# Routing rows turned by VectorE through DRAM instead of by TensorE, with a new order in the first expert tile

**Trace summary.** How to read it: one execution, slowest core, us unless ns; L and a number is a source line. 1 busy time by engine, 2 the same in 40 slices (tenths; PEclk the granted TensorE clock), 3 DMA queues, 4 the chain that set the end, 5 groups by cost and what they waited for, 6 DMA issues and landing times.

```text
span 1387.1 us, 24159 instructions
## 1 busy us (share of the span) xinstructions
PE 1361.0 (98%) x8336; PEld 1214.2 (88%) x8336; DVE 937.6 (68%) x1874; ACT 738.6 (53%) x1576; POOL 397.7 (29%) x348
## 2 busy tenths in 40 slices
PE   7999999999999999999999999999989999999997
PEld 5888888888888888888888888989778998998996
DVE  8996788887688888668888866677334424533431
ACT  6876576665667676666667665665022312421320
POOL 4422253533244353224444332322101001001001
PEclk9999999999999999999999999999989999999999
DMA  9629021221002222101122000402532322431101
GB/s 237 174 73 299 1 67 35 75 52 49 2 24 52 52 56 46 50 1 49 42 52 60 1 24 1 118 1 84 142 106 95 107 58 96 151 109 61 48 24 37
DMA packets 152012, 97.52 MB, mean 70 GB/s; under 512 B 112952, under 2 KB 137272, under 8 KB 151616
## 3 DMA queue, kind: packets, MB, share of 16 engines
q1 hardware_dynamic: 145904, 76.84, 21.3%
q0 software_dynamic: 5824, 18.92, 3.7%
q10 hardware_dynamic: 144, 0.07, 0.0%
HBM read 76.88 MB, written 28.39 MB: 76 GB/s over the span
## 4 chain that ended last, share of the span: by engine, by line
PE 93%; DVE 3%; ACT 1%; DMA 1%; issue 1%; SPq 0%; POOL 0%; POOLq 0%; DVEq 0%
PE ps L622 23%; PE ps L623 23%; PE ps L624 23%; PE ps L817 15%; PE ps L716 2%; PE ps L738 1%; PE ps L722 1%; PE ps L837 1%; PE ps L836 1%; PE ps L727 1%; PE ps L758 1%; PE ps L708 1%; PE ps L679 0%; DMA xq<-scratch 0%; DMA q_sb<-q 0%
## 5 line engine op out<-in xcount | busy, mean ns | idle before, releaser
L1554 POOL TENSOR_TENSOR g_lo<-gs,g_hi 128x384 fp32r<-128x384 f32 x191 | 196.6, 1029 | 563.5 <-ACT g_hi L902 563.3
L622 PE MATMUL ps<-x_hi,wi_hi 128*128 128x384 f32 x768 | 277.7, 362 | 0.0
L623 PE MATMUL ps<-x_lo,wi_hi 128*128 128x384 f32 x768 | 260.1, 339 | 0.0
L624 PE MATMUL ps<-x_hi,wi_lo 128*128 128x384 f32 x768 | 260.0, 339 | 0.0
L890 ACT ACTIVATE usq<-ps 128x384 f32<-128x384 f32 x192 | 94.0, 490 | 279.9 <-PE ps L624 277.7
L623 PE MATMUL ps<-wo_lo,g_hi 128*128 128x512 f32 x570 | 226.8, 398 | 0.0
L622 PE MATMUL ps<-wo_hi,g_hi 128*128 128x512 f32 x570 | 225.7, 396 | 0.0
L624 PE MATMUL ps<-wo_hi,g_lo 128*128 128x512 f32 x570 | 225.1, 395 | 0.0
L1082 DVE SCALAR_TENSOR_TENSOR gs<-gs,ps 128x384 f32<-128x384 f32 x192 | 105.7, 551 | 138.0 <-ACT gs L897 136.7
L1085 DVE TENSOR_TENSOR gs<-gs,usq 128x384 f32<-128x384 f32 x192 | 170.0, 885 | 0.0
L622 PEld LDWEIGHTS ps<-x_hi,wi_hi 128*128 128x128 f32 x768 | 144.4, 188 | 5.8 <-issue 0.2
(11 more groups left out here) (248 smaller groups left out, 2532.4 us busy)
## 6 DMA issues: line engine op xcount, KB each, us to landing
w_raw<-w SPq DMA_DIRECT2D x10, 2048.0 KB, 8.6
scratch<-pad_d SPq DMA_DIRECT2D x8, 1156.5 KB, 17.9
xq<-scratch SPq DMA_DIRECT2D x96, 96.0 KB, 2.5
v_sb<-v SPq DMA_DIRECT2D x60, 144.0 KB, 3.3
k_sb<-k SPq DMA_DIRECT2D x56, 144.0 KB, 3.2
q_sb<-q SPq DMA_DIRECT2D x56, 144.0 KB, 2.9
in_raw<-w_in SPq DMA_DIRECT2D x8, 512.0 KB, 5.3
out_raw<-w_out SPq DMA_DIRECT2D x8, 512.0 KB, 5.7
```

What stands on the lines that cost most here:

```text
L622: mm(out_, a_hi, b_hi, start=first, stop=False)
L623: mm(out_, a_hi, b_lo, start=False, stop=False)
L624: return mm(out_, a_lo, b_hi, start=False, stop=last)
L1554: G.tensor_tensor(g_lo[:, (s - 1) % 3], gs[:, (s - 1) % 2], g_hi[:, (s - 1) % 3].bitcast(F32), ALU.subtract).then_inc(glo_ready, 1)
```

**Old kernel.**

| what | value |
|---|---|
| median of 3 runs | 1388.88 us (1387.47 to 1391.05) |
| the profiled execution | 1388.99 us, span 1387.1 us, mean granted clock 0.994 |
| PE busy | 1361.0 us (98%) |
| DVE / ACT / POOL busy | 937.6 (68%) / 738.6 (53%) / 397.7 us (29%) |
| chain that ended last, by engine | PE 93%, DVE 3%, ACT 1%, DMA 1%, issue 1% |
| load of 2048 KB of expert weights, to landing | 8.6 us |
| load of 96 KB of rows (xq), to landing | 2.5 us |
| load of 144 KB of q, to landing | 2.9 us |

**Reference program.**

```python
q_s = exp(q - max(q, -1)); q_s /= sum(q_s, -1) + 1e-9      # 8 x 8 heads, 576 x 64
k_s = exp(k - max(k, 2)); k_s /= sum(k_s, 2) + 1e-9
x = q_s @ (k_s^T @ v)                                       # -> 4608 x 512
h = x @ w_in                                                # 512 -> 2048
y = (h - tanh(h)) @ w_out                                   # 2048 -> 512
logits = (y / |y|) @ (emb / |emb|)^T / tau                  # 8 experts
e = argmax(logits); gate = softmax(logits)[e]
out = gate * (relu(y @ w1[e]) @ w2[e])                      # 512 -> 1024 -> 512
```

**Modification.** In the eleven blocks routed while the dense layer runs, the rows y go to a DRAM tensor `y_d` in one store (768 KB), come back in groups of 128 rows, each as four quarters of the columns on 32 partitions (256 KB a group), and VectorE turns them into the PSUM bank where TensorE put them before. The columns are taken in the order i, c (every fourth), and the embeddings are permuted to match on the host. The last block still is turned by TensorE. g_hi and g_lo have two buffers instead of three, which makes room for `yq`. SyncE walks the same slots as the other engines and asks for q, k and v in the slot where their buffers come free. In the first tile VectorE's last two h splits lie inside the work on the table, four of the five scalings come ahead of the turning of tile 1's rows, the row loads come ahead of the second expert's weights, and `first` waits for t_lo chunk by chunk.

```diff
+    SP=(("load", -9),),                                  # EVENTS
...
-ROUTE = {0: ("squares",), 1: ("norms", "turn:0"), 2: ("pieces:0",), 3: ("logits:0",), 4: ("turn:1",), 5: ("pieces:1",),
+ROUTE = {0: ("squares", "store", "fetch:0"), 1: ("norms", "turn:0"), 2: ("pieces:0", "fetch:1"), 3: ("logits:0",), 4: ("turn:1",),
+         5: ("pieces:1", "fetch:2"), 6: ("logits:1",), 7: ("turn:2",), 8: ("pieces:2",), 9: ("logits:2", "choose"), 10: ("ranks",),
...
+ROUTE_TURN = 1, 4, 7
...
-    g_hi, g_lo = sb("g_hi", [P, 3, BLK], F32R), sb("g_lo", [P, 3, BLK], F32R)
+    g_hi, g_lo = sb("g_hi", [P, 2, BLK], F32R), sb("g_lo", [P, 2, BLK], F32R)
+    yq = sb("yq", [P, QUADS, SLICE], F32)
...
+        def route_part(what, j, g):                       # SyncE
+            if what == "store":
+                sp.wait_ge(y_copied, j * 3 + 6)
+                sp.wait_ge(yT_ready, j * 3 + 3)
+                sp.dma_start(y_d.rearrange("(g p) d -> p g d", p=P), yrow[:, :, 0:D]).then_inc(y_stored, 16)
+            elif what == "fetch":
+                if g == 0:
+                    sp.wait_ge(y_stored, j * 16 + 16)
+                else:
+                    sp.wait_ge(yT_ready, j * 3 + g + 3)
+                for a in range(QUADS):
+                    sp.dma_start(yq[a * QP:(a + 1) * QP],
+                                 y_d[g * P:(g + 1) * P, a * SLICE:(a + 1) * SLICE].rearrange("(t p) d -> p t d", p=QP)).then_inc(yq_in, 16)
...
-        sp.wait_ge(second_known, 1)
-        second_expert(load_w1, w1_ready)
         sp.wait_ge(tab_ready, 1)
...
         load_rows(entry(1, T_ROW, ROWS - TT), 1)
+        sp.wait_ge(second_known, 1)
+        second_expert(load_w1, w1_ready)
...
         def route_part(what, j, g):                       # TensorE
-            if what == "turn":
-                if g == 0:
-                    pe.wait_ge(ss_ready, j * 3 + 3)
-                else:
-                    pe.wait_ge(lg_copied, j * 3 + g)
-                rows_turned(j, g, C)
-            elif what == "logits":
+            if what == "logits":
...
-            if fc == 0:
-                pe.wait_ge(tlo_ready, DC * (n + 1))
             for dc in range(DC):
+                if fc == 0:
+                    pe.wait_ge(tlo_ready, DC * n + dc + 1)
...
-                act.wait_ge(l2_done, done(m, s, -4))
-                nc.scalar.copy(g_hi[:, (s - 1) % 3], gs[:, (s - 1) % 2]).then_inc(ghi_ready, 1)
+                act.wait_ge(l2_done, done(m, s, -3))
+                nc.scalar.copy(g_hi[:, (s - 1) % 2], gs[:, (s - 1) % 2]).then_inc(ghi_ready, 1)
...
+        def y_turned(j, g):                               # VectorE
+            if g == 0:
+                dve.wait_ge(ss_ready, j * 3 + 3)
+            dve.wait_ge(yq_in, j * (16 * QUADS * GPB) + 16 * QUADS * (g + 1))
+            V.transpose(C[:].rearrange("p (c t i) -> p c t i", c=DC, t=QUADS),
+                        yq[:].rearrange("p t (i c) -> p c t i", c=DC)).then_inc(yT_ready, 1)
...
             elementwise(m + (s + 2) // SUPER, (s + 2) % SUPER)
             at_ = route_at(m, s)
+            if at_ and at_[1] in ROUTE_TURN:
+                y_turned(at_[0], ROUTE_TURN.index(at_[1]))
...
-        for fc in range(5, FC2):
-            h_split(0, fc)
+        h_split(0, 5)
...
+        h_split(0, 6)
         link(V.tensor_reduce(tiles, g36, axis=AX.X, op=ALU.add))
...
         link(V.tensor_reduce(turns[:], picks[:], axis=AX.X, op=ALU.add))
-        scaled(0, 0)
+        h_split(0, 7)
...
-                if n > 0:
-                    scaled(n, 0)
-                scaled(n, 1)
+                ahead_ = 2 if n else GROUPS - 1
+                for i in range(ahead_):
+                    scaled(n, i)
                 if n + 1 < TILES:
                     with live(dve, n + 1):
                         rows_turned(n + 1)
-                for i in range(2, GROUPS):
+                for i in range(ahead_, GROUPS):
                     scaled(n, i)
```

More of the change, by code:

```diff
@@ L86 @@
         "k:0 q:0 k:1 q:1 k:2 q:2 k:3 q:3 v:0 v:1 v:2 v:3 wi:0 k:4 q:4 wi:1 wo:0 rest:0 v:4 wi:2 wo:1 q:5 k:5 "
-        "v:5 wi:3 q:6 k:6 wi:4 v:6 wo:2 q:7 k:7 v:7 wi:5 wo:3 wi:6 wo:4 wi:7 wo:5 wo:6 wo:7 q:8 k:8 v:8 q:9 "
-        "k:9 v:9"),
+        "v:5 wi:3 q:6 k:6 wi:4 v:6 wo:2 q:7 k:7 v:7 wi:5 wo:3 wi:6 wo:4 wi:7 wo:5 wo:6 wo:7"),
     PE=order(
@@ L126 @@
 ROUTE_STEPS = 8 + 6
-ROUTE = {0: ("squares",), 1: ("norms", "turn:0"), 2: ("pieces:0",), 3: ("logits:0",), 4: ("turn:1",), 5: ("pieces:1",),
-         6: ("logits:1",), 7: ("turn:2",), 8: ("pieces:2",), 9: ("logits:2", "choose"), 10: ("ranks",),
+ROUTE = {0: ("squares", "store", "fetch:0"), 1: ("norms", "turn:0"), 2: ("pieces:0", "fetch:1"), 3: ("logits:0",), 4: ("turn:1",),
+         5: ("pieces:1", "fetch:2"), 6: ("logits:1",), 7: ("turn:2",), 8: ("pieces:2",), 9: ("logits:2", "choose"), 10: ("ranks",),
          11: ("dest",), 12: ("scatter:0", "scatter:1"), 13: ("scatter:2",)}
 ROUTE_FIRST = 9, 11
+ROUTE_TURN = 1, 4, 7
 def constants():
@@ L315, in build @@
     tail_ps = A, Bk, y_ps[2]
+    y_d = nc.dram_tensor("y_d", [BLK, D], F32, kind="Internal").ap()
     scratch = nc.dram_tensor("scratch", [ROWS, ROW], F32, kind="Internal").ap()
@@ L338, in build @@
         sem(x) for x in ("oa_ready", "ob_ready", "xhi_a", "xhi_b", "xlo_a", "xlo_b"))
+    y_stored, yq_in = sem("y_stored"), sem("yq_in")
     h_ready, u_ready, s_ready, big_ready, poly_step, diff_done, poly_ready, g_ready = (
@@ L492, in load_unit @@
             sp.wait_ge(qTb_ready, u - 1)
+            hold(sp)
             load(q_sb[:, par], q_d, q_in, u, par)
             sp.wait_ge(kv_ready, u - 1)
+            hold(sp)
             load(k_sb[:, par], k_d, k_in, u, par)
@@ L537, in _, with part, slot @@
             sp.dma_start(scratch[REGION * e:REGION * e + TT, :], pad_d).then_inc(pads_stored, 16)
-        with sp.Fori(5, UNITS // 2) as i:
-            load_unit(i * 2, 0)
-            load_unit(i * 2 + 1, 1)
+        def part(what, u, hf, c, par, t):
+            load_unit(u, par)
+        def route_part(what, j, g):
+            if what == "store":
+                sp.wait_ge(y_copied, j * 3 + 6)
+                hold(sp)
+                sp.wait_ge(yT_ready, j * 3 + 3)
+                hold(sp)
+                sp.dma_start(y_d.rearrange("(g p) d -> p g d", p=P), yrow[:, :, 0:D]).then_inc(y_stored, 16)
[4 more added lines that the diff above has]
+                    sp.wait_ge(yT_ready, j * 3 + g + 3)
+                hold(sp)
+                for a in range(QUADS):
+                    sp.dma_start(yq[a * QP:(a + 1) * QP],
+                                 y_d[g * P:(g + 1) * P, a * SLICE:(a + 1) * SLICE].rearrange("(t p) d -> p t d", p=QP)).then_inc(yq_in, 16)
+        def slot(m, s):
+            attention("SP", m, s, part)
+            at_ = route_at(m, s)
+            if at_:
+                route(*at_, route_part)
         def load_w1(e):
@@ L547, in load_w2 @@
             sp.dma_start(w2_raw[:], w2[ds(e, 1)].rearrange("o (c p) n -> p (o c) n", p=P)).then_inc(raw_in[1], 16)
[L549 to L553, removed]
         def load_rows(row, j):
@@ L562, in load_rows, with first_w1, first_rows @@
             sp.dma_start(gd[0:REST, j, GROUPS - 1], scratch[ds(row + FULL, REST), D:ROW]).then_inc(gd_in[j], 16)
-        sp.wait_ge(h_ready, done(3, 2 * FC1 - 1))
-        sp.wait_ge(rows_stored, 16 * GPB * (NBLK - 2))
-        load_rows(sp.value_load(e_row[0:1, 0:1], min_val=0, max_val=ROWS - TT), 0)
+        known = []
+        def first_w1():
+            sp.wait_ge(qTb_ready, UNITS)
+            sp.wait_ge(kv_ready, UNITS)
+            sp.wait_ge(first_known, 1)
+            known.append(sp.value_load(e_first[0:1, 0:1], min_val=0, max_val=E - 1))
+            load_w1(known[0])
+        def first_rows():
+            sp.wait_ge(h_ready, done(3, 2 * FC1 - 1))
+            sp.wait_ge(rows_stored, 16 * GPB * (NBLK - 2))
+            load_rows(sp.value_load(e_row[0:1, 0:1], min_val=0, max_val=ROWS - TT), 0)
+        walk(sp, slot, {EARLY + 1: first_w1, 33: first_rows})
+        e0 = known[0]
         sp.wait_ge(h_ready, NCH + PRIME)
@@ L649, in second_product @@
                     t = slice(g * P, (g + 1) * P)
-                    mm(y_ps[g], g_hi[:, s % 3, t], wo_hi[:, c], start=False, stop=False)
-                    mm(y_ps[g], g_hi[:, s % 3, t], wo_lo[:, c], start=False, stop=False)
+                    mm(y_ps[g], g_hi[:, s % 2, t], wo_hi[:, c], start=False, stop=False)
+                    mm(y_ps[g], g_hi[:, s % 2, t], wo_lo[:, c], start=False, stop=False)
                 pe.wait_ge(glo_ready, done(m, s))
@@ L654, in second_product @@
                     t = slice(g * P, (g + 1) * P)
-                    last = mm(y_ps[g], g_lo[:, s % 3, t], wo_hi[:, c], start=False, stop=c == FC1 - 1)
+                    last = mm(y_ps[g], g_lo[:, s % 2, t], wo_hi[:, c], start=False, stop=c == FC1 - 1)
                 last.then_inc(l2_done, 1)
@@ L663, in second_product @@
                 t = slice(g * P, (g + 1) * P)
```

(15 more changed lines are left out.)

**Effect.** The edit saved 0.77% of the run time.

The kernel takes 1379.38 us (median of 4 runs, 1378.17 to 1379.63) against 1389.97 us before on the same chip: ratio 0.9923, 95% interval 0.9905 to 0.9942. That is 10.6 us less, where 24.3 us had been forecast.

The account below looks back on a forecast made before the run. TensorE was taken to bound the kernel, busy 1361.0 of 1387.1 us. From 1388.9 us, minus 14.5 (transposes), minus 10.8 (first expert tile), plus 1 (not hidden) gave 1364.6 us, range 1360.5 to 1371.

Parts of the forecast that it names:

- TensorE saves 14 us by the transposes: Eleven routed blocks of the dense layer: 33 transpose groups at 0.44 us each leave TensorE's queue, 14.5 us saved.
- the first tile, 10.8 us: First expert tile: TensorE's 9.0 us wait for the scaling and 1.8 us of low clock behind it go.
- stay hidden, apart from about 1 us in all: Eleven routed blocks: VectorE's transposes and the DRAM trip were to cost TensorE only about 1 us in all.
- well ahead of TensorE's need: VectorE, busy 68% of the span, was said to run its element work early enough to hide the transposes.
- its deadline: Routed blocks: fetched rows should land about when VectorE first used the turned rows, 360.31 us, give or take 1 us.
- that chain: Routed blocks: VectorE and ScalarE stand in order behind a late round trip; TensorE runs out of g, about 3 us each.
- 0.72 us for VectorE's transpose: Each of VectorE's 33 transposes in the routed blocks, taken as 1.44 / 2 us of one on 128x576.
- the round trip through DRAM: Routed blocks: storing 768 KB takes some 5 us, fetching 256 KB with its issues some 4 to 5 us.
- The rival that was named: Eleven blocks: round trip 5 us longer than estimated adds 33 us, about 1398 us; slower was given 0.03.
- The two-deep g buffers and the loads by slot: Routed blocks: these were to add no wait, their conditions being met earlier in TensorE's order.

**Why the prediction was wrong.**

**What held: TensorE saves 14 us by the transposes.** The forecast took 0.44 us for each of 33 groups, 14.5 us. In the slots they had stood in TensorE is 14.2 us quicker.

**What held: the first tile, 10.8 us.** TensorE had waited 9.0 us there for a scaling that stood on VectorE behind the turning of rows still in transfer, and then ran nine matmuls at 0.43 instead of 0.23 us. From the start of the first tile to that of the second it now takes 61.9 instead of 72.6 us, 10.7 us less. This is the whole of the measured gain: with the transposes put back on TensorE and all else of the change kept, the kernel took 1379.22 us against 1379.38. (That they agree so closely is in part luck: with the transposes back, the first tile started 0.9 us later and took 1.7 us less, as the granted clock stayed at full where it fell to 0.50 for 3.3 us with the change.)

**What failed: that VectorE's 33 transposes "stay hidden, apart from about 1 us in all".** They cost 15.4 us. The dense stage, in which the rows are routed, ends no earlier: the first tile starts at 948.46 us, before at 946.74. The main cause is that VectorE's transpose stands in the middle of the element work that feeds TensorE, and ScalarE, which splits off the high piece, stands in order behind it. ScalarE waited 2.3 us for each of the 33 transposes, 75.2 us in all; before, it waited 2.8 us in all for those of TensorE. Most of that ScalarE could spare (its waits for TensorE's first products fell from 277.7 to 209.9 us), but right behind the turn the next chunk's square, g_hi, g_lo, the last piece of y and a reduction over the keys on VectorE (`kfold`) come later than TensorE wants them, and TensorE waits in the slots that use them. In the slots of the three groups' logits it lost 7.3, 1.8 and 5.3 us over the eleven blocks, and 1.0 us once in the last block, where it waits for the choice of experts.

Three shares of it were measured. With the turns of groups 1 and 2 put at the end of the slot before, same instructions and nearly the same durations, the losses of those groups were gone and the first tile started 7.3 us earlier; the kernel took 1370.69 us, 8.7 us less, of which 1.7 us come from the clock in the first tile, which did not fall in that run. With VectorE making the high piece of group 0 as well, so that ScalarE had no wait behind it, the slot of that group's logits shortened by 3.5 us more, though VectorE had 11 copies more to do. The 4.1 us left in that slot all lay in the six blocks in which TensorE waits for `kfold`; there VectorE's own time counts, and with the transpose at its short form as well they fell to 2.1 us.

**The step that failed in the reasoning** was to take VectorE's mean of 68% busy, and "well ahead of TensorE's need", for slack. What counts is the work right behind the turn, on two engines that each keep their order, and there the slack was less than the turn took: ScalarE had been idle for 1.09 us ahead of the next square, and now stood 2.79 us behind the turn. The forecast also set its deadline by the wrong user. It asked whether the data would land when VectorE first uses the turned rows, at 360.31 us; but before the change ScalarE had taken them at 358.54 us. After it the transpose itself starts at 360.44 us, and ScalarE gets to its high piece at 361.56 us, 3.0 us later than before, and to its next square 1.8 us later. The forecast named that chain, but only as the effect of a late transfer.

**A term mis-sized: 0.72 us for VectorE's transpose.** It took 1.095 us. The 0.72 us came from a transpose that reads 32 neighbouring floats (two of 128x576 in 1.44 us, which overlap; one alone takes 0.78 us); this one reads every fourth. With neighbouring columns it took 0.715 us, and the first tile started at 939.16 us, 9.3 us earlier, 8.8 us of it in the slots. The Trainium skill, page "SBUF — State Buffer", section "Door 1: The DMA port swizzle", says in its note on SBUF cachelines that consecutive accesses to one line of 16 bytes run at full rate and each access that crosses to a new line pays a penalty. By that rule the step of 16 bytes pays on every element, and the trace agrees: 1.095 against 0.715 us for the same 512 elements.

The two causes overlap, since a shorter transpose also shortens ScalarE's wait: with both the high piece and the places changed and the transpose at its short form, the dense stage ended 11.8 us earlier than before the change, of the 14 us that TensorE was given. Some 2 us stay, in three blocks in which TensorE waits for `kfold`.

**What held: the round trip through DRAM.** The rival that was named had a round trip 5 us too long, with VectorE and ScalarE standing in order behind it. The order was the right worry, the round trip was not: the store landed in 3.9 us, a quarter in 2.0 us, and VectorE was not idle once ahead of the 33 transposes. The time that the rival gave, 1398 us, did not come, as the loss was 1.4 us a block and not 3. The two-deep g buffers and the loads by slot cost nothing either: with TensorE turning again, the slots in question were within 0.01 us of before.

**What to carry to other kernels.**

Taking work from the engine that bounds a kernel paid nothing here as long as those who feed that engine stood in order behind the moved work: 14.2 us given, 15.4 us lost. Moved to the end of a slot, behind the feeding work, two thirds of the same instructions cost nothing. So look at the two slots after the move, follow the chain of consumers on every engine, find the first user of the moved result, and ask where in a slot the new work can stand without anybody waiting behind it. Compare such variants stage by stage: here a fall of the clock in another stage was worth 1.7 us of the total. And take the duration of the new instruction from one with the same access pattern, not only the same size.

**What was not expected of the hardware.**

A transpose of 128x512 floats by VectorE takes 1.095 us when it reads every fourth float and 0.715 us when it reads runs of 32, with PSUM as target in both. TensorE's weight load of 128x128 floats takes 209 instead of 141 ns when it reads every fourth column, while its transposing matmul grows only from 273 to 284 ns. Behind 24 matmuls of 128x8 the granted clock fell to 0.50 for 3.3 us in the kernel after, and stayed at 1.00 in another kernel with the same work at that place.
